# Seven block products for eight in the second layer's gate and value products

### Which function is being tuned?

```python
# n_tokens, d_model, d_ff = 2304, 512, 1536
def _moe2_ref(x, w_gate, w_val, w_out, rms_g):
    rms = np.sqrt(np.mean(x * x, axis=-1, keepdims=True) + 1e-06)
    xn = x / rms * rms_g
    g = xn @ w_gate
    silu = g * (1.0 / (1.0 + np.exp(-g)))
    val = xn @ w_val
    return (silu * val @ w_out).astype(np.float32)
```

### Which lines change?

The gate and value products are taken over pairs of chunks ("supers", 3 of them) and over pairs of 128-column tiles. One such product (`n`, 12 in a super: gate and value of 6 pairs of tiles) has 2 x 2 blocks of weights (two halves of K, two tiles) and 2 x 2 blocks of tokens (two halves of K, two chunks). It is made by seven block products of 6 matmuls each by Strassen's scheme, in Winograd's form, in place of eight. The first two products of all 36 (`PLAIN`) are made as before.

The sums of weights (`S1` to `S4`) are made on GpSimd for each product, from weights that are now loaded again in every super; high and low parts of all seven weight operands are made for each product as well. The sums of tokens are made once per super on VectorE. Sums of products are made in PSUM where they can be; two copies (`u2`, `p5`), one copy from bank to bank (`seed_u2`) and two additions on VectorE (`c12`, `c22`) do the rest. The out product is no longer interleaved: it follows as a stage of its own behind the 12 products of a super, with 6 tiles of 128 tokens in 6 PSUM banks. Its weights are loaded and split again in each super. The squares for the norm of supers 2 and 3 move from GpSimd to ScalarE and VectorE; both chunks of the first super get their norm during the first layer's last chunk.

The core of the diff (the declarations and the plumbing of the norm, of `plain_product` and of the out product's tiles are left out):

```diff
-UNITS2 = 3 * F2
+SUPERS = CHUNKS // 2
+GROUPS = F2
+ALL = SUPERS * GROUPS
+PLAIN = 2
+(A11, A12, S1, S2, S3, A22, S4), (PLAIN_A21, PLAIN_A22) = range(7), (4, 5)
+OUT_BANK = (0, 1, 2, 3, 6, 7)
...
+            def load_wop(n):
+                if n < 2:
+                    sp.wait_ge(down_done, (CHUNKS - 1) * F1 + 3 + 2 * n)
+                need(sp, w_low1, n - 1)
+                need(sp, w_low2, n - 1)
+                need(sp, w_low_s, n - 2 - PLAIN + 1)
+                w = (w_gate, w_val)[n % 2]
+                f = n % GROUPS // 2 * 2
+                for i, slots in enumerate((slice(0, 2), slice(5, 7))):
+                    src = w[:, (f + i) * P:(f + i + 1) * P].rearrange("(t p) f -> p t f", p=P)
+                    dst = wop[n % 2][:, slots].rearrange("p s c -> p (s c)").rearrange("p (t f) -> p t f", t=DT)
+                    sp.dma_start(dst, src).then_inc(wop_in[n % 2], 16)
...
+            def weight_sums(n):
+                w, base = wop[n % 2], 4 * (n - PLAIN)
+                pool.wait_ge(wop_in[n % 2], 32 * (n // 2 + 1))
+                pool.tensor_tensor(w[:, 2], w[:, 5], w[:, 6], ALU.add).then_inc(w_sum, 1)
+                pool.wait_ge(w_sum, base + 1)
+                pool.tensor_tensor(w[:, 3], w[:, 2], w[:, 0], ALU.subtract).then_inc(w_sum, 1)
+                pool.tensor_tensor(w[:, 4], w[:, 0], w[:, 5], ALU.subtract).then_inc(w_sum, 1)
+                pool.wait_ge(w_sum, base + 2)
+                pool.tensor_tensor(w[:, 7], w[:, 1], w[:, 3], ALU.subtract).then_inc(w_sum, 1)
+            def low_of_sums(n):
+                pool.wait_ge(w_high1, n + 1)
+                pool.tensor_tensor(wHL[n % 2][:, S1:S3 + 1, 1], wop[n % 2][:, 2:5],
+                                   wHL[n % 2][:, S1:S3 + 1, 0].bitcast(F32), ALU.subtract).then_inc(w_low_s, 1)
+            for n in range(ALL):
+                if PLAIN <= n + 1 < ALL:
+                    low_of_sums(n + 1)
+                if PLAIN <= n + 2 < ALL:
+                    weight_sums(n + 2)
...
+            def weight_high1(n):
+                act.wait_ge(wop_in[n % 2], 32 * (n // 2 + 1))
+                if n < 2:
+                    act.wait_ge(up_done, (CHUNKS - 1) * F1 + (7, 10)[n])
+                else:
+                    act.wait_ge(p7_done, n - 1)
+                if n >= PLAIN:
+                    act.wait_ge(w_sum, 4 * (n - PLAIN) + 3)
+                k = 5 if n >= PLAIN else 2
+                act.activation(wHL[n % 2][:, 0:k, 0], wop[n % 2][:, 0:k], ACT.Copy).then_inc(w_high1, 1)
+            def weight_high2(n):
+                if n < PLAIN:
+                    act.activation(wHL[n % 2][:, PLAIN_A21:PLAIN_A22 + 1, 0], wop[n % 2][:, 5:7], ACT.Copy)\
+                        .then_inc(w_high2, 1)
+                    return
+                act.wait_ge(w_sum, 4 * (n - PLAIN) + 4)
+                if n < 2 + PLAIN:
+                    act.wait_ge(p7_done, n - 1)
+                else:
+                    act.wait_ge(b_full, n - 1)
+                act.activation(wHL[n % 2][:, A22:S4 + 1, 0], wop[n % 2][:, 6:8], ACT.Copy).then_inc(w_high2, 1)
...
+            def seed_u2(n):
+                s, l = n // GROUPS, n % GROUPS
+                act.wait_ge(p1_done, n - PLAIN + 1)
+                if l == 0:
+                    act.wait_ge(o_dve, 3 * (s - 1) + 1)
+                elif n % 2:
+                    act.wait_ge(u_done, silus(n // 2 - 1, 2))
+                act.activation(ps[:, bank_of(n, 1), 0:N], ps[:, bank_of(n, 0), 0:N], ACT.Copy).then_inc(seeded, 1)
+            def copy_p5(n):
+                act.wait_ge(p5_done, n - PLAIN + 1)
+                need(act, c22_done, n - PLAIN)
+                act.activation(p5[:], ps[:, bank_of(n, 2), 0:N], ACT.Copy).then_inc(p5_copied, 1)
+            def copy_u2(n):
+                act.wait_ge(p6_done, n - PLAIN + 1)
+                need(act, c12_done, n - 2 - PLAIN + 1)
+                act.activation(u2[n % 2][:], ps[:, bank_of(n, 1), 0:N], ACT.Copy).then_inc(u2_copied, 1)
+            def silu_a(n):
+                act.wait_ge(a_full, n + 1)
+                need(act, u_done, silus(n // 2 - 1, 3 if n > 2 else 4))
+                act.activation(silu[:, 0, 0], ps[:, bank_of(n, 0), 0:N], ACT.Silu).then_inc(silu_done, 1)
+            def silu_b(n):
+                act.wait_ge(b_full, n + 1)
+                act.activation(silu[:, 0, 1], ps[:, bank_of(n, 1), 0:N], ACT.Silu).then_inc(silu_done, 1)
+            def silu_col2(n):
+                act.wait_ge(c12_done, n - PLAIN + 1)
+                act.wait_ge(c22_done, n - PLAIN + 1)
+                act.activation(silu[:, 1], col2[n % 2][:], ACT.Silu).then_inc(silu_done, 1)
...
+            def first_sums(s):
+                even, odd = xr[0], xr[1]
+                dve.wait_ge(op_high, 4 * s + 2)
+                dve.wait_ge(op_low, 4 * s + 2)
+                dve.tensor_tensor(even[:, 0:2], odd[:, 0:2], even[:, 0:2], ALU.subtract).then_inc(t_sum, 1)
+                dve.wait_ge(t_sum, 4 * s + 1)
+                dve.tensor_tensor(odd[:, 0:2], odd[:, 2:4], odd[:, 0:2], ALU.subtract).then_inc(t_sum, 1)
+            def other_sums(s):
+                even, odd = xr[0], xr[1]
+                dve.wait_ge(t_sum, 4 * s + 2)
+                dve.tensor_tensor(odd[:, 2:4], odd[:, 2:4], even[:, 0:2], ALU.subtract).then_inc(t_sum, 1)
+                dve.wait_ge(t_sum, 4 * s + 3)
+                dve.tensor_tensor(even[:, 2:4], even[:, 2:4], odd[:, 2:4], ALU.subtract).then_inc(t_sum, 1)
+            def sums_low(s, i):
+                dve.wait_ge(op_high, 4 * s + 4 - i)
+                dve.tensor_tensor(xt[i][:, 1], xr[i][:], xt[i][:, 0].bitcast(F32), ALU.subtract).then_inc(op_low, 1)
...
+            def c22(n):
+                dve.wait_ge(p7_done, n + 1)
+                col2_wait(n)
+                dve.wait_ge(p5_copied, n - PLAIN + 1)
+                dve.tensor_tensor(col2[n % 2][:, 1], ps[:, bank_of(n, 1), 0:N], p5[:], ALU.add)\
+                    .then_inc(c22_done, 1)
+            def c12(n):
+                dve.wait_ge(e_full, n + 1)
+                dve.wait_ge(u2_copied, n - PLAIN + 1)
+                dve.tensor_tensor(col2[n % 2][:, 0], ps[:, bank_of(n, 2), 0:N], u2[n % 2][:], ALU.add)\
+                    .then_inc(c12_done, 1)
...
+            def multiply(n, bank, k, x, start):
+                for i in range(2):
+                    for m, (a, b) in enumerate(PASSES):
+                        mm = pe.matmul(ps[:, bank, 0:N], wHL[n % 2][:, k, b, i * P:(i + 1) * P], alternate(x[:, a, i]),
+                                       start=start and i == 0 and m == 0, stop=i == 1 and m == 2, skip_group_check=True)
+                return mm
...
+            def first_product(n):
+                s, l = n // GROUPS, n % GROUPS
+                g = n // 2 - 1
+                pe.wait_ge(w_low1, n + 1)
+                pe.wait_ge(op_low, 4 * s + 1)
+                if l < 2 and s:
+                    pe.wait_ge((o_act, o_dve)[l], 3 * (s - 1) + 1 + l)
+                elif n < 2 + PLAIN:
+                    pe.wait_ge(silu_done, 4)
+                elif n % 2 == 0:
+                    pe.wait_ge(silu_done, silus(g, 1))
+                if n % 2:
+                    pe.wait_ge(u_done, silus(g, 3) if g else 4)
+                multiply(n, bank_of(n, 0), A11, low(xb[0]), True).then_inc(p1_done, 1)
+            def last_products(n):
+                s = n // GROUPS
+                pe.wait_ge(c22_done, n - PLAIN + 1)
+                pe.wait_ge(w_low2, n + 1)
+                pe.wait_ge(op_low, 4 * s + 4)
+                multiply(n, bank_of(n, 2), S4, high(xb[1]), False).then_inc(e_full, 1)
+                multiply(n, bank_of(n, 1), A22, high(xt[0]), False).then_inc(b_full, 1)
+            def fifth_product(n):
+                s, l = n // GROUPS, n % GROUPS
+                pe.wait_ge(op_low, 4 * s + 4)
+                if l == 0 and s:
+                    pe.wait_ge(o_act, 3 * (s - 1) + 2)
+                need(pe, c12_done, n - 2 - PLAIN + 1)
+                multiply(n, bank_of(n, 2), S1, low(xt[0]), True).then_inc(p5_done, 1)
+            def middle_products(n):
+                s, l = n // GROUPS, n % GROUPS
+                alone = l == 0 or n == PLAIN
+                pe.wait_ge(w_low_s, n - PLAIN + 1)
+                if alone:
+                    fifth_product(n)
+                pe.wait_ge(op_low, 4 * s + 3)
+                pe.wait_ge(seeded, n - PLAIN + 1)
+                multiply(n, bank_of(n, 1), S2, high(xt[1]), False).then_inc(p6_done, 1)
+                if not alone:
+                    fifth_product(n)
+                multiply(n, bank_of(n, 0), A12, high(xb[0]), False).then_inc(a_full, 1)
+                pe.wait_ge(u2_copied, n - PLAIN + 1)
+                multiply(n, bank_of(n, 1), S3, low(xt[1]), False).then_inc(p7_done, 1)
+            def products(n):
+                s, l = n // GROUPS, n % GROUPS
+                first_product(n)
+                if n - 1 >= PLAIN and l:
```

(213 more changed lines are left out.)

471 lines of the change are left out of this document (315 added, 156 removed).

### What does the profiler show before the change?

The page is one execution under the profiler, slowest core; times in us unless marked ns, Lnnn a source line. Parts: engine busy times, 40 slices in busy tenths (PEclk is TensorE's granted clock), DMA queues, the critical chain, the costliest instruction groups (busy, mean ns, idle before and its releaser), DMA issues.

```text
span 1021.8 us, 17019 instructions
## 1 busy us (share of the span) xinstructions
PE 999.4 (98%) x6740; PEld 920.2 (90%) x6740; DVE 622.0 (61%) x946; ACT 414.7 (41%) x755; POOL 156.1 (15%) x143
## 2 busy tenths in 40 slices
PE   8999999989999999999999899999999999999997
PEld 5767676789999999999999898999999999999997
DVE  5888888778788888877988865523224124123111
ACT  4555544434444544444444455423224214214211
POOL 4455456200000000000400030030030030030000
PEclk9999999999999999999999999999999999999999
DMA  7566765211010010100012055020020010200101
GB/s 178 156 164 164 193 169 164 68 53 32 1 34 30 32 31 20 42 0 31 31 32 62 21 162 179 11 63 1 1 62 2 19 45 1 62 1 1 31 1 31
DMA packets 107574, 60.84 MB, mean 60 GB/s; under 512 B 63088, under 2 KB 98032, under 8 KB 107504
## 3 DMA queue, kind: packets, MB, share of 16 engines
q1 hardware_dynamic: 106160, 59.30, 20.6%
q10 hardware_dynamic: 1344, 0.56, 0.2%
HBM read 45.62 MB, written 14.22 MB: 59 GB/s over the span
## 4 chain that ended last, share of the span: by engine, by line
PE 84%; DVE 8%; ACT 3%; issue 2%; DMA 2%; ACTq 0%; DVEq 0%
PE ps L1065 26%; PE ps L1019 14%; PE ps L1000 14%; PE ps L1083 13%; PE ps L963 4%; PE ps L970 4%; PE ps L957 4%; PE ps L945 2%; DVE elementwise L787 1%; DVE elementwise L777 1%; DVE elementwise L793 1%; DVE elementwise L790 1%; PE ps L977 1%; PE ps L1130 1%; ACT elementwise L551 1%
## 5 line engine op out<-in xcount | busy, mean ns | idle before, releaser
L1000 PE MATMUL ps<-xHL,w_in_slots 128*128 128x384 f32 x1152 | 197.5, 328 | 4.6 <-DVE elementwise L797 4.6
L1000 PEld LDWEIGHTS ps<-xHL,w_in_slots 128*128 128x128 f32 x1152 | 189.8, 190 | 5.7 <-issue 4.4
L1019 PE MATMUL ps<-gHL,w_early 128*128 128x384 f32 x1008 | 172.4, 328 | 2.6 <-DVE gHL L801 2.6
L1019 PEld LDWEIGHTS ps<-gHL,w_early 128*128 128x128 f32 x1008 | 166.5, 191 | 2.9 <-DVE gHL L801 2.9
L1065 PE MATMUL ps<-xHL,w_in_slots 128*128 128x384 f32 x792 | 139.5, 326 | 1.9 <-DVE ub L882 1.2
L1065 PEld LDWEIGHTS ps<-xHL,w_in_slots 128*128 128x128 f32 x792 | 131.2, 189 | 4.4 <-DVE ub L882 1.6
L882 DVE TENSOR_TENSOR ub<-ps,silu 128x384 f32<-128x384 f32 x72 | 40.0, 556 | 144.7 <-PE ps L1065 122.2
L1065 PE MATMUL ps<-xHL,w_early 128*128 128x384 f32 x720 | 127.1, 326 | 0.2
L1065 PEld LDWEIGHTS ps<-xHL,w_early 128*128 128x128 f32 x720 | 119.2, 189 | 1.9 <-DVE ub L882 0.4
L625 ACT ACTIVATE uHL<-ub 128x384 fp32r<-128x384 f32 x72 | 37.6, 523 | 205.3 <-PE ps L1083 180.0
L885 DVE TENSOR_TENSOR uHL<-ub,uHL 128x384 fp32r<-128x384 f32 x72 | 44.6, 620 | 114.3 <-ACT uHL L625 114.3
(11 more groups left out here) (119 smaller groups left out, 1404.5 us busy)
## 6 DMA issues: line engine op xcount, KB each, us to landing
stage<-in_moe_w_out SPq DMA_DIRECT2D x28, 256.0 KB, 3.0
xraw<-x_scratch SPq DMA_DIRECT2D x12, 384.0 KB, 4.2
x_scratch<-x2sb SPq DMA_DIRECT2D x6, 768.0 KB, 3.3
xraw<-x_scratch SPq DMA_DIRECT2D x6, 768.0 KB, 5.8
out_x<-osb SPq DMA_DIRECT2D x17, 256.0 KB, 3.0
raw_q<-in_q SPq DMA_DIRECT2D x32, 128.0 KB, 3.1
raw_v<-in_v SPq DMA_DIRECT2D x32, 128.0 KB, 2.4
stage<-in_moe_w_in SPq DMA_DIRECT2D x16, 256.0 KB, 3.3
```

Of the source, the lines that this page charges most:

```text
L1000: mm = pe.matmul(ps[:, f % 4, 0:N], w[:, b, t], alternate(xHL[par][:, a, t]), start=n == 0, stop=n == 11, skip_group_check=True)
L1019: mm = pe.matmul(ps[:, 4 + t, 0:N], slot_of(f)[:, b, t * P:(t + 1) * P], alternate(gHL[f // 2 % 2][:, f % 2, a]), start=f == 0 and n == 0, ...
```

### What were the times without the change?

| what | value |
| --- | --- |
| measured time, median of 3 runs | 1024.36 us (1023.35 to 1024.94) |
| span of the profiled execution | 1021.8 us |
| TensorE matmul busy (PE) | 999.4 us, 98% of the span |
| VectorE busy (DVE) | 622.0 us, 61% |
| ScalarE busy (ACT) | 414.7 us, 41% |
| GpSimd busy (POOL) | 156.1 us, 15% |
| mean granted TensorE clock | 0.993 of full speed |

### Did it help?

Run time went down by 2.5%.

The kernel took 998.34 us after the change (median of 4 runs, 998.28 to 999.45) against 1024.03 us before (4 runs, 1023.35 to 1024.94): a ratio of 0.9752, 95% interval 0.9738 to 0.9765. The profiled execution took 999.45 us, and its span was 997.6 us against 1021.8 us, 24.2 us less.

What follows compares the result with a forecast made beforehand. TensorE, full in the second layer, was taken to bound the kernel still: 1024.4 us less 33.2 us of matmuls plus 7 us coming back (3 + 2 + 2), near 998 us; 989 to 1012 us in 8 of 10 cases.

Steps and rivals of the forecast that it cites:

- The first part: Second layer: TensorE, always busy, sets the pace; six matmuls fewer in 34 of 36 products take off 33.2 us.
- Waits inside the products: VectorE's `c22` must end within one block product, 0.975 us; TensorE loses perhaps 0.1 us in each product, 3 us.
- All fit: Under a product's 42 matmuls, 6.83 us: ScalarE's 4.1, VectorE's 3.6, GpSimd's 4.9 us; TensorE should still bound.
- The strongest way to a slower time: High parts, low parts, next sums: 6 us; GpSimd a third slower: 8 us a product, about 1038 us whole.
- The turns: Into and out of the three out stages of the second layer: 2 us come back.
- The first layer: In its last chunk, norms of two chunks must be ready in place of one: 2 us come back.

### Why was the prediction right, and which of its terms were not?

**The main cause.** The time fell by 25.7 us (1024.03 to 998.34 us) because TensorE, which paced the second layer, has 204 matmuls fewer, six in each of 34 products. At the 0.1625 us between two of them in rows of before and after that is 33.2 us. When six matmuls were put back into each product and all else of the change was left, the kernel took 1024.11 us beside 1022.73 us before, a ratio of 1.001 (1.000 to 1.002): the rest of the change gains nothing in sum. Of the 33.2 us not all came back, because TensorE now waits 8.9 us in the second layer, 6.4 of them for what hangs on GpSimd's sums of weights: with these cut to 8 of 256 columns it waited 2.5 us.

**The time, 998 us forecast and 998.34 us measured, was right, in part because errors of its terms cancelled.** The forecast was 33.2 us for the matmuls, less 3 us for waits of TensorE for VectorE's addition `c22`, 2 us at the turns into and out of the three out stages, and 2 us in the first layer's last chunk. By the starts of the matmuls the account is 33.5 us (two matmuls for the norm moved into the first layer as well), less 5.9 us for more waits in the second layer (8.9 in place of 3.1), 3.0 us for a first layer that ends later (its last matmul starts at 596.88 in place of 593.91 us) and 0.4 us at the end, 24.2 us in the profiled execution. The luck is in the waits: 5 us were forecast and 8.9 came, but the 3.1 us that TensorE had waited before, which the forecast put at nothing, went.

**The first part, that TensorE's count of matmuls sets the gain: right.** Each out stage runs its 216 matmuls without a gap, at 0.216 us each, so moving them was free, as forecast.

**Waits inside the products: too small, by 2.6 times.** The step was "perhaps 0.1 us in each product, 3 us". TensorE waited 7.8 us inside the products, and not evenly: 14 times for `c22`, 7.6 us of its weight loads' idle time with the two turns. The reason given, that `c22` must end within one block product, names the last link and not the cause: with the same one block product of room, but sums cut to 8 of 256 columns, these waits fell to 1.4 us. Moving a block product so that `c22` had two of room brought nothing: its waits fell to 0.2 us, but TensorE waited 8.4 us in all, about 6 us of it for VectorE's multiplication of two tiles, which that order had made later, and the time did not fall (1000.21 us, ratio 0.9772 against 0.9752).

**"All fit" under 6.83 us, the time of a product's 42 matmuls: this is the step that failed.** Each engine by itself still fitted; the chain across GpSimd and ScalarE, put at 6 us, took 7.09 us a turn and did not. GpSimd's five operations were put at 4.9 us a product and took 6.34 us; VectorE was put at 3.6 us and took 5.0 us (by the groups: `c22` and `c12` 1.1, low parts 2.4, multiplications 1.5). At the least, a sum of 256 took 0.72 us and the low parts of 768 took 2.04 us in the trace after the change (1.82 us in other runs), and four of the one and one of the other make 4.9 us (4.7); what was left out is that these two engines lengthen each other. GpSimd's sums went to 1.06 to 1.5 us and VectorE's low parts of 512 from 0.68 to as much as 2.3 us when they met, while VectorE's operations with one operand in PSUM stayed at 0.55 us. On this the Trainium skill has a rule in "SBUF — State Buffer", section "Who interferes with whom": a VectorE instruction with two inputs in SBUF contends with a GpSimd instruction that reads SBUF, and the later one is held up for the other's whole instruction. The trace agrees on which operations are lengthened, with the numbers above, and on how long: VectorE's multiplication of two tiles started, in 14 of 17 cases, 1.03 to 1.06 us after the start of GpSimd's low parts, ended about 0.8 us behind their end and took 2.11 to 2.13 us, against 0.95 us in the three cases where GpSimd did nothing.

**The strongest way to a slower time named the right chain and the wrong size.** It was GpSimd's low parts and sums and ScalarE's high parts, one behind the other, at 6 us, and 8 us if GpSimd were a third slower. In the first super the turns from 611.23 to 660.89 us took 7.09 us each (49.66 us for seven), 0.3 us over the 6.83 us of the matmuls. It was thus no longer hidden, but cost a few us and not 40. The condition nearly came true, since GpSimd took 29% longer than put (6.34 for 4.9 us); but only some 4.3 of the chain's 6 us are GpSimd's. Of these the three sums in the chain took 3.2 us in place of 2.2, the low parts 2.3 in place of 2.1. Its share is measured: with the sums cut to 8 of 256 columns the waits fell from 8.9 to 2.5 us and the kernel took 991.88 us; with the sums made in full but waited for by nobody, they fell to 4.3 us, at 994.96 us. So about 4.6 of the 6.4 us that hang on GpSimd's sums are sums that come late, since there VectorE's operations were held up as long as in the changed kernel (3.35 and 3.37 us a product). That the rest is VectorE held up directly is a reading, not shown: it is the difference of two profiled executions, and the ratios of the two runs, 0.9699 (0.9676 to 0.9722) and 0.9713 (0.9696 to 0.9729), overlap. A kernel with small sums and idle additions behind them (995.18 us, 5.0 us of waits) could not tell these apart by its time, since the idle additions made the next sums late too.

**The turns: 2 us forecast, 1.1 us measured,** 0.55 us at each of the two turns between supers, where TensorE waits once behind the out stage; into the out stages it does not wait. **The first layer: 2 us forecast, 3.0 us measured.** Of these, 2.33 us are a wait at 545.8 us for VectorE's work on the activation that the kernel before does not have; 0.33 us are the two matmuls for the norm, and 0.4 us the kernel was already behind at 470 us, ahead of the last chunk. Two further waits, at 581.5 and 591.4 us, make 3.5 us together, but the kernel before has as much there (2.73 us at 577.7 us and two of 0.4 us). No run left out the second chunk's norm by itself, so that this term's cause is read from the trace and not shown.

### What carries over to other kernels?

Fewer matmuls on an engine that is always busy come back as time, less what it then waits for its helpers: here 25.7 of 33.2 us. Put them back by repeating one to see whether anything else of a large change matters. When work moves to helpers, add up their time for one turn of the loop as they run beside each other, not alone, and follow the chain across them, not only each one's sum: here 4.9 us became 6.34 us, and a chain across three engines that seemed to have 0.8 us to spare was 0.3 us too long. A wait that the profile puts on the last link can be moved elsewhere by reordering without becoming shorter, so cut the load of the chain and not the last link: that took 6.4 us off the waits here, and the reordering as good as none.

### What did the runs show of the hardware that was not expected?

The same operation of VectorE took 0.68 to 2.32 us (low parts of 512 from SBUF, 1.56 us on the mean for the second of the two in a product), while additions with one operand in PSUM kept to 0.54 to 0.56 us in all 68 cases; the difference is what GpSimd did at the time: the low parts took 0.68 to 0.69 us in the three cases of the second one in which GpSimd did nothing, and 1.21 us or more in the other 33. VectorE's multiplication of two tiles, from SBUF too, shows the same (least, median and greatest ns):

```profile
L1191 DVE TENSOR_TENSOR col<-ps,p x34: 542/545/558, 615.4 to 942.7; 128x384 f32<-128x384 f32 x34
L1197 DVE TENSOR_TENSOR col<-ps,u x34: 544/558/560, 617.3 to 947.0; 128x384 f32<-128x384 f32 x34
...
L1220 DVE TENSOR_TENSOR u<-col,silu x17: 948/2116/2131, 627.2 to 948.4; 128x768 f32<-128x768 f32 x17
```

A wait of TensorE can cost more than itself. In the changed kernel TensorE waited 2.33 us at 545.8 us and then ran at a granted clock of 0.50, 1.2 GHz, until 551.7 us, with a matmul every 0.32 us in place of 0.1625, which cost about 1.6 us more. In the run with the repeated block product a wait of the same 2.33 us at the same place was followed by full clock, 2.4 GHz. The kernel before fell in the same way behind its wait of 2.73 us at 577.7 us, so this cost does not enter the difference of the two profiled executions. The stretches behind the waits, of the changed kernel, of the run with the repeated block product, and of the kernel before (granted clock is the third number from the end, a mean over the stretch):

```profile
549.00:551.00 2.00, 2.00 (x8) 2.00 (x7) 2.00 (x3) 1.35 (x3) 0.00 (x0) 0.50 0.04 8
```

```profile
548.00:550.50 2.50, 2.50 (x17) 2.50 (x17) 2.47 (x5) 1.85 (x3) 0.00 (x0) 1.00 0.03 7
```

```profile
581.00:584.00 3.00, 3.00 (x14) 3.00 (x13) 2.97 (x3) 0.42 (x1) 0.00 (x0) 0.61 0.00 0
```

In the first two, eight matmuls in 2.00 us against 17 in 2.50 us. Why the one run fell and the other did not stays open; the 1.6 us are of the size of the spread between executions of one kernel here.
